# Sliding-window attention by pairs of heads, ahead of two MLPs, on one core of Trainium2

**Profile.** How to read it: one execution, slowest core, us unless ns; L and a number is a source line. 1 busy time by engine, 2 the same in 40 slices (tenths; PEclk the granted TensorE clock), 3 DMA queues, 4 the chain that set the end, 5 groups by cost and what they waited for, 6 DMA issues and landing times.

```text
span 540.8 us, 8442 instructions
## 1 busy us (share of the span) xinstructions
PE 526.2 (97%) x2694; PEld 447.6 (83%) x2694; DVE 332.4 (61%) x822; ACT 279.8 (52%) x605; POOL 144.0 (27%) x213
## 2 busy tenths in 40 slices
PE   7799989999999999999999999999999999999997
PEld 5798979999778888888888888888888888888886
DVE  5789986997667865544434353434458865656651
ACT  4687876888434343534343444343436654455541
POOL 3857774777099990000000000000000000000000
PEclk9989998999999999999999999999999999999999
DMA  5577761320430000000000000000000000000001
GB/s 124 146 235 227 237 213 49 96 65 0 171 142 0 0 0 1 1 0 0 0 0 0 1 0 0 0 0 0 1 0 1 21 36 23 19 19 19 19 19 58
DMA packets 8338, 26.32 MB, mean 49 GB/s; under 512 B 1408, under 2 KB 3456, under 8 KB 7040
## 3 DMA queue, kind: packets, MB, share of 16 engines
q1 hardware_dynamic: 8320, 26.09, 15.3%
HBM read 22.94 MB, written 3.15 MB: 48 GB/s over the span
## 4 chain that ended last, share of the span: by engine, by line
PE 76%; POOL 11%; issue 6%; DVE 3%; DMA 2%; ACT 1%; DVEq 0%; SPq 0%; POOLq 0%; ACTq 0%
PE ps L1104 24%; PE ps L1089 23%; PE ps L1139 12%; PE ps L1118 12%; POOL probs L430 7%; POOL v_lo L456 2%; POOL sink_probs L426 2%; PE ps L1125 2%; DMA k_sb<-in_k_t 1%; PE ps L979 1%; PE ps L1030 1%; ACT probs L519 1%; PE ps L986 1%; DMA limits_raw<-in_limits 1%; DVE act_hi L865 0%
## 5 line engine op out<-in xcount | busy, mean ns | idle before, releaser
L865 DVE CAST act_hi<-act_sq 128x512 fp32r<-128x512 f32 x48 | 26.2, 545 | 121.3 <-ACT act_sq L594 121.3
L589 ACT ACTIVATE ps<-ps 128x512 f32<-128x512 f32 x48 | 28.0, 583 | 137.9 <-PE ps L1089 137.9
L1089 PE MATMUL ps<-x_hi,w_in_hi 128*128 128x512 f32 x192 | 75.1, 391 | 0.0
L1104 PE MATMUL ps<-act_hi,w_out_hi 128*128 128x512 f32 x192 | 74.8, 390 | 0.1
L1089 PE MATMUL ps<-x_lo,w_in_hi 128*128 128x512 f32 x192 | 74.7, 389 | 0.0
L1104 PE MATMUL ps<-act_lo,w_out_hi 128*128 128x512 f32 x192 | 74.7, 389 | 0.0
L1104 PE MATMUL ps<-act_hi,w_out_lo 128*128 128x512 f32 x192 | 74.7, 389 | 0.0
L1089 PE MATMUL ps<-x_hi,w_in_lo 128*128 128x512 f32 x192 | 74.7, 389 | 0.0
L979 PE MATMUL ps<-k_sb,q_sb 128*128 128x128 f32 (+5 forms) x256 | 54.5, 351 | 6.8 <-DMA k_sb<-in_k_t 6.1
L430 POOL TENSOR_TENSOR probs<-probs,row_inv 128x256 f32<-128x256 f32 (+2 forms) x80 | 50.5, 656 | 35.4 <-DVE row_inv L762 35.4
L979 PEld LDWEIGHTS ps<-k_sb,q_sb 128*128 128x128 f32 x256 | 43.5, 204 | 12.1 <-issue 6.4
(11 more groups left out here) (111 smaller groups left out, 1053.8 us busy)
## 6 DMA issues: line engine op xcount, KB each, us to landing
w_in_raw<-in_w_in SPq DMA_DIRECT2D x4, 1024.0 KB, 7.3
w_out_raw<-in_w_out SPq DMA_DIRECT2D x4, 1024.0 KB, 7.5
v_raw<-in_v SPq DMA_DIRECT2D x16, 224.0 KB, 2.5
k_sb<-in_k_t SPq DMA_DIRECT2D x16, 216.0 KB, 4.2
q_sb<-in_q_t SPq DMA_DIRECT2D x16, 192.0 KB, 3.8
out<-out_sb SPq DMA_DIRECT2D x12, 256.0 KB, 2.0
w_in_raw<-in_w_in SPq DMA_DIRECT2D x1, 2048.0 KB, 7.6
w_out_raw<-in_w_out SPq DMA_DIRECT2D x1, 2048.0 KB, 12.1
```

Of the source, the lines that this page charges most:

```text
L589: nc.scalar.activation(ps[:, H_BANK + u, :], ps[:, H_BANK + u, :], ACT.Relu).then_inc(relu_done, 1)
L865: dve.tensor_copy(act_hi[:, u, :], act_sq[:, u, :]).then_inc(act_hi_done, 1)
L1089: last = mm(ps[:, H_BANK + u, :], w[:, u, c, :], x[:, c, t * TILE1:(t + 1) * TILE1], start=(c == 0 and m == 0), stop=(c == DC - 1 and m == 2))
L1104: last = mm(ps[:, Y_BANK + c, :], w[:, u, c * P:(c + 1) * P], a[:, u, :], start=(first and m == 0), stop=(final and m == 2), skip_group_ch ...
```

**Timings so far.**

| what | value |
|---|---|
| runs | 536.48, 537.35, 539.86 us; median 537.35 |
| profiled execution, first to last instruction | 540.8 us |
| PE busy | 526.2 us, 97% of the span |
| DVE, ACT, POOL busy | 332.4, 279.8, 144.0 us |
| mean granted TensorE clock | 0.994 of 2.4 GHz |
| DMA | 26.32 MB, mean 49 GB/s |

**Computes.**

```python
scores = scale * np.matmul(q, k.transpose(0, 1, 3, 2))      # scale = 1/sqrt(64)
keep = (pos[None, :] < n_sink) | ((rel >= 0) & (rel < window))   # 4 sinks, window 128
scores = np.where(keep, scores, -1e9)
scores = scores - np.max(scores, axis=-1, keepdims=True)
a = np.exp(scores)
a = a / (np.sum(a, axis=-1, keepdims=True) + 1e-09)
attn = np.matmul(a, v)                 # (2, 8, 768, 64)
x = attn as (1536, 512)
h = np.maximum(x @ w_in, 0.0)          # 512 x 2048
x = h * h @ w_out                      # 2048 x 512
h = x @ w2_in                          # 512 x 1024
e = np.exp(h - max(h)); sm = e / (sum(e) + 1e-9); solu = h * sm
out = ((solu - mean) / np.sqrt(var + 1e-6) * g_ln) @ w2_out
```

**Modification.** Only the attention changes, with the loads that feed it:

- **Scores in two row tiles.** q and k of a pair are loaded together, head 0 in partitions 0 to 63 and head 1 in 64 to 127, with no padding. Each scores matmul has 64 rows; the two heads follow each other matmul by matmul and write different banks. The blocks are taken as pieces [0, 1], [2], [3], [4], [5] and groups of pieces (`GROUPS`); a piece fits one bank a head, two banks a head in turn.
- **`SINK_CAP`** goes from 32 to 16, `BAND` from 288 to 272.
- **Masks** are applied with negated sign, so that the minimum is the negated maximum itself and no negation follows; the result goes to `probs`, and the exponentials are taken **in place** with scale -1.
- **Sinks of both heads at once.** POOL gathers 2 heads x 4 blocks x 16 columns = 128 columns (`gather_sinks`), and one transposition turns them. `v_sinks` is a zero-filled tile with the sink rows of v on a block diagonal; four matmuls of 128 columns, full rows and columns, add both heads' sinks (`weigh_sinks`).
- **Values in plain fp32 in two column tiles.** `v_sb` holds v as loaded, 64 columns; head 0 writes partitions 0 to 63 and head 1 64 to 127 of the output banks. v_hi, v_lo, pt_hi, pt_lo and all that made them go; the turned probabilities are copied once, even units by ACT and odd ones by DVE.
- **SP.** One q and one k DMA a pair, and for v two DMAs and eight small ones of 16 rows x 64 columns for the sinks. `load_v(p)` waits for `pv_done` of pair p-2.
- **No loops over pairs**: the pairs are written out on every engine.

```diff
-SINK_CAP = 32
+SINK_CAP = 16
+PIECES = [[0, 1], [2], [3], [4], [5]]
+GROUPS = [[0], [1, 2], [3, 4]]
+NP, NG = len(PIECES), len(GROUPS)
...
 # SP
+            def load_v(p):
+                b = p % 2
+                for u in range(2):
+                    sp.dma_start(v_sb[:, b, u, :, :], v[2 * p + u, :, 0:QB, :]).then_inc(v_in[b], 16)
+                if p < 2:
+                    sp.wait_ge(sinks_zero, 1)
+                for u in range(2):
+                    for i in range(LATE):
+                        rows = HEAD_DIM * u + SINK_CAP * i
+                        sp.dma_start(v_sinks[rows:rows + SINK_CAP, b, i, HEAD_DIM * u:HEAD_DIM * (u + 1)],
+                                     v[2 * p + u, SINK_CAP * i:SINK_CAP * (i + 1), QB, :]).then_inc(v_in[b], 16)
...
+            def banded_loads():
+                load_w1(1)
+                for p in range(2, PAIRS):
+                    sp.wait_ge(scores_done, NP * (p - 1))
+                    load_qk(p)
+                    if p <= W1_PARTS:
+                        load_w1(p)
+                    sp.wait_ge(pv_done, p - 1)
+                    load_v(p)
...
 # POOL
+                for p in range(PAIRS):
+                    for k in range(NG):
+                        pool.wait_ge(inv_done, NG * p + k + 1)
+                        for n in GROUPS[k]:
+                            for i in PIECES[n]:
+                                scale_block(p, i)
+                    gather_sinks(p)
...
 # ACT
+                        for u in range(2):
+                            last = nc.scalar.activation(probs[:, b, u, cols], probs[:, b, u, cols], ACT.Exp, scale=-1.0,
+                                                        bias=neg_max[:, b, u, i:i + 1], accum_out=row_sum[:, b, u, i:i + 1])
...
+                for p in range(PAIRS):
+                    for m in range(NG):
+                        if m == 0 and p > 0:
                             x_high(p - 1)
+                        copy_turned(p, 2 * m)
+                        if p < LAST:
+                            exps(p + 1, m)
...
 # DVE
+                            last = dve.tensor_tensor_reduce(
+                                out=probs[:, b, u, BAND_AT[i]:BAND_AT[i] + BAND_WIDTH[i]],
+                                in0=ps[:, score_bank(g, u), start:start + BAND_WIDTH[i]], in1=mask[:, :],
+                                scale=-SCALE, scalar=-LOWEST, op0=ALU.add, op1=ALU.min, accum_out=neg_max[:, b, u, i:i + 1])
+                        last.then_inc(masked, 1)
...
+                for p in range(PAIRS):
+                    for m in range(NG):
+                        if m == 0:
+                            invert(p, 2)
+                        elif p < LAST:
+                            invert(p + 1, m - 1)
+                        if p < LAST:
+                            mask_group(p + 1, m)
+                        copy_turned(p, 2 * m + 1)
+                        if m == 0 and p > 0:
                             x_low(p - 1)
...
 # PE
+                    if n == 0:
+                        pe.wait_ge(qk_in[b], 16 * QK_LOADS * (p // 2 + 1))
+                    if g >= 2:
+                        pe.wait_ge(masked, QB * ((g - 2) // NP) + PIECES[(g - 2) % NP][-1] + 1)
+                    for i in PIECES[n]:
+                        start = BAND_AT[i] - BAND_AT[PIECES[n][0]]
+                        key = BAND * (max(i - 1, 0) // 2) + P * (max(i - 1, 0) % 2)
+                        for u in range(2):
+                            rows = slice(HEAD_DIM * u, HEAD_DIM * (u + 1))
+                            keys = k_sb[rows, b, :, :].rearrange("d g k -> d (g k)")
+                            last = mm(ps[:, score_bank(g, u), start:start + BAND_WIDTH[i]], q_sb[rows, b, i * P:(i + 1) * P],
+                                      keys[:, key:key + BAND_WIDTH[i]], start=True, stop=True)
...
+                    for u in range(2):
+                        mm(ps[HEAD_DIM * u:HEAD_DIM * (u + 1), X_BANK + col // HALF, col % HALF:col % HALF + size], v_sb[:, b, u, j, :],
+                           pt_sb[:, j, width * u + at:width * u + at + size],
+                           start=(j == 0 or (j == 2 and at == P)), stop=False, skip_group_check=True)
...
+                for k in range(NG):
+                    score_group(0, k)
+                score_group(1, 0)
+                for p in range(PAIRS):
+                    for m in range(NG):
+                        if m == 0 and p > 0:
+                            weigh_key(p - 1, 4)
+                            weigh_key(p - 1, 5)
+                            weigh_sinks(p - 1)
+                        turn_unit(p, 2 * m)
+                        turn_unit(p, 2 * m + 1)
+                        if m > 0:
+                            weigh_key(p, 2 * m - 2)
+                            weigh_key(p, 2 * m - 1)
+                        ahead = NG * p + m + NG + 1
+                        if ahead < MACROS:
+                            score_group(ahead // NG, ahead % NG)
+                        if p == LAST and m > 0:
+                            if m == 1:
+                                pe.wait_ge(masked, QB * PAIRS)
+                            hidden(0, 0, 0, range(2 * m - 2, 2 * m))
+                weigh_key(LAST, 4)
+                weigh_key(LAST, 5)
+                weigh_sinks(LAST)
+                hidden(0, 1, 1)
```

More of the change, by code:

```diff
@@ L292, in wait, with x_rows @@
         eng.wait_ge(semaphore, count)
-    QK_LOADS, V_LOADS = 2, 1
+    QK_LOADS = 2
+    V_LOADS = 2 + 2 * LATE
     WARM_UPS = 6
[L296 to L310, removed]
+    LAST = PAIRS - 1
+    MACROS = NG * PAIRS
+    def x_rows(p, part, half):
+        start = (p // DC) * SEQ + HALF * half
+        return part[:, p % DC, start:start + HALF]
     block = nc.Block()
@@ new lines, in banded_loads, with general_loads @@
+            def banded_loads():
[7 more added lines that the diff above has]
+                    load_v(p)
+            def general_loads():
+                load_w1(1)
+                for p in range(2, PAIRS):
+                    sp.wait_ge(gen_out, 2 * QB * (p - 1))
+                    load_qk(p)
+                    load_v(p)
+                    if p <= W1_PARTS:
+                        load_w1(p)
@@ L963, in _ @@
             mm = nc.tensor.matmul
-            def bank_scores(p, u, bank):
-                h = 2 * p + u
-                keys = k_sb[:, u, :, :].rearrange("d g k -> d (g k)")
-                if bank == 0:
-                    pe.wait_ge(qk_in[u], 16 * QK_LOADS * (p + 1))
-                if bank < 2:
-                    wait(pe, row_negmax, 2 * h - 1 + bank)
-                for i in range(QB):
-                    at, end = max(BAND_AT[i], 512 * bank), min(BAND_AT[i] + BAND_WIDTH[i], 512 * (bank + 1))
-                    if at < end:
-                        key = BAND * (max(i - 1, 0) // 2) + P * (max(i - 1, 0) % 2) + at - BAND_AT[i]
-                        last = mm(s_ps[:, at:end], q_sb[:, u, i * P:(i + 1) * P], keys[:, key:key + end - at], start=True, stop=True)
-                last.then_inc(scores_done, 1)
@@ new lines, in turn, with turn_unit @@
+            def turn(p, u, n, to, src):
+                at = to + (2 * P * u if n < QB - 1 else P * u)
+                return nc.tensor.transpose(ps[:, PT_BANK + n % 2, at:at + P], probs[:, p % 2, u, src:src + P], identity[:, :])
+            def turn_unit(p, n):
+                unit = UNITS * p + n
+                pe.wait_ge(probs_ready, (QB + 1) * p + min(n + 2, QB))
+                if unit >= 2:
+                    pe.wait_ge(pt_even if n % 2 == 0 else pt_odd, unit // 2)
+                for u in range(2):
+                    last = turn(p, u, n, 0, own_at(n))
+                    if n < QB - 1:
+                        last = turn(p, u, n, P, prev_at(n + 1))
+                if n == QB - 1:
+                    pe.wait_ge(probs_ready, (QB + 1) * (p + 1))
+                    sinks = sink_probs[:, p % 2, :, :, :].rearrange("p u i s -> p (u i s)")
+                    last = nc.tensor.transpose(ps[:, PT_BANK + n % 2, 2 * P:3 * P], sinks, identity[:, :])
+                last.then_inc(turned, 1)
```

502 lines of the change are left out of this document (167 added, 335 removed).

**Effect.**

| | runs | median us |
|---|---|---|
| before | 4, 536.48 to 541.20 | 538.61 |
| changed | 4, 512.81 to 518.31 | 514.85 |

A forecast was written before the change was run, and what follows sets the result against it. It saw PE, DVE and ACT all nearly full in the attention, with SP's queue taking over. The attention would end at 110 us instead of 139.7, 29.7 us off 537.35: forecast 508, 8 in 10 from 491 to 526.

The forecast's parts named there:

- What takes over: SP's queue: Attention loads: ten v DMA issues stand ahead of the next pair's q and k, setting a floor of 12.0 us a pair.
- The tiles run at once: Attention matmuls on PE: both heads' row and column tiles overlap, 8.3 us a pair; rival without overlap 18%, 524 us.
- PE's 9.5 us: PE's work in an attention pair: 8.3 us with both overlaps plus 1.2 for the ends of tiled groups.
- half a matmul alone at each end: Six tiled groups a pair on PE: half a matmul runs unpaired at each end, 0.2 us a group, 1.2 in all.
- The sum with no overlap: PE's work in an attention pair if neither row nor column tiles run at once: 13.2 us.
- my two bounds: PE's cost for each change of tile layout, some nine a pair: 0 to 0.17 us; the low end was taken.
- The sum, where it failed: Whole attention: pair 0 ends at 27.5 us, then 13.0, 12.5, three of 12.0, 8.7, 9.3 and 2.75; end at 110.
- clock falls behind every wait of the loop, but not lastingly: Rival for PE's clock in the attention: pairs of 13.5 to 14 us, 516 to 520 us in all; chance 8%.
- the loop: Attention cycle from `pv_done` through SP's issues, q and k landing and PE's work to the next `pv_done`: 12.0 us a pair.
- The ends: First and last parts of the attention: pair 0 ending at 27.5 us, pair 6 8.7, pair 7 9.3, `hidden(0, 1)` 2.75.
- Slower by the clock: Rival: waits leave PE at 1.2 GHz through the attention, 17.8 us a pair, 550 us in all; chance 4%.
- The engines bound: Rival: small DMAs issue faster, q and k come in time, an attention pair takes PE's 9.5 us, 493 us; chance 20%.

The follow-up runs named there:

- the same rows: Changed kernel with q and k issued ahead of v, head 1's scores computed from head 0's q and k in one row tile: 524.4 us.
- the same columns: Changed kernel with q and k issued ahead of v, both heads' value matmuls writing partitions 0 to 63, one column tile: 518.2 us.
- both: Changed kernel with q and k issued ahead of v, both heads' scores in one row tile and values in one column tile: 542.65 us.
- the heads apart: Changed kernel with q and k issued ahead of v, all head 0 matmuls before head 1's in score groups and two-block value groups: 515.65 us.
- masks first: Changed kernel with q and k issued ahead of v, DVE masking a score group before inverting row sums: 500.1 us.

**Why the prediction was right, and where it was short.**

- **What takes over: SP's queue.** Right in kind and size. Forecast 12.0 us a pair with k issued 5.25 us behind `pv_done`, landed at 9.45, and 2.6 us of PE behind it; measured 11.5 to 11.7, k issued at 5.0, landed 3.6 to 3.8 us later, and 2.65 us of PE. Reordering or merging the issues removed it.
- **The tiles run at once.** Right: the runs with the same rows, the same columns and both cost 19.3, 13.1 and 37.5 us (542.65 - 505.1). With the late rise of the clock taken off, which is 5 us of the first and 4.5 of the last, the overlap of both tiles is worth some 33 us, an estimate: nearly all of the 34 that the change had to give (538.9 to 505.1), and more than the 23.8 that it gave. What else the change removes (v_lo, pt_lo, high parts, zeros) only makes room on ACT, DVE and POOL.
- **PE's 9.5 us.** The sum was 0.3 short: with the masks out of the way a pair takes 9.82. One term had the right size for the wrong reason. I charged 0.2 us for "half a matmul alone at each end" of six tiled groups (1.2 us) and took changes of layout at nothing. There is no such half matmul: even with the heads apart a group took 1.12 us. What costs is the change of layout, at 0.15 us: nine are 1.35, which makes 9.65. The sum with no overlap, 13.2, comes to 14.55 with them, where that run's pair took 14.66. The rule of the Trainium skill that I weighed and put at the high end only (TensorEngine Tiling (Array Packing), Key Properties: switching the mode drains the engine) is the one that the trace bears out: each switch has a cost, near the upper of my two bounds (0 and 0.17). Whether it is a drain, the trace doesn't say.
- **The sum, where it failed.** The terms that were mis-sized are pairs 2 and 3: forecast 12.5 and 12.0, measured 13.93 and 16.29 in the profiled execution, 5.7 us together, while the attention ended 5.9 us later than forecast. The other terms nearly cancel: pair 0 and the pairs 1, 4 and 5 were 2.7 us too high together, the ends (below) some 3 us too low. The excess of the two pairs came with PE's waits of 1.88 and 3.47 us for k, after which the clock was near half. The first wait was longer than the 1.05 of a quiet pair since the eight small issues took 4.50 us instead of 3.67, the second also since k took 5.5 us to land instead of 3.8. The clock's part of the excess is 3.8 us. I had counted that as a rival of its own at 8% ("clock falls behind every wait of the loop, but not lastingly") and nothing of it in the sum; it came behind two of the loop's five waits. The run with a mean clock of 1.000 took 512.81, still 4.8 us over the forecast. Only the slowest run has a trace, so how the others divide their time is not shown. Why k landed late in that one pair isn't settled: the last megabytes of w1 had been issued 13 us before k was.
- **The ends.** Pair 0 ended at 25.9 instead of 27.5. Pair 6 took 10.3 us (91.80 to 102.09) instead of 8.7, pair 7 10.5 instead of 9.3: I took off the work of the score groups that are gone there, and counted no waits for masks (0.26 us, and as much inside the group) or for the last copies, which the timeline has at 0.65 and 0.67 us. `hidden(0, 1)` took 3.3 us (112.56 to 115.86) instead of 2.75.
- **Slower by the clock.** The rival didn't come: the mean clock is 0.983 at worst. In the pairs, tiled matmuls without waits leave it at full rate: a stretch of 40 us with no overlap and the pair of 9.82 us with masks first both have 1.00. Before the clock had risen it was otherwise: in the run with the same rows PE was busy without a pause from 6.17 to 18.84 us and still ran at half rate.
- **The engines bound** needed the loop out of the way. Even then ACT and DVE set waits through DVE's order of masks and inversions, 5 us in all, which the account of work by engine (8.3 of 9.5 us on DVE forecast, 7.5 of 9.82 measured) couldn't show.

**What to carry to other kernels.**

When a change lightens the engines, write down what stands in each DMA queue between two things that wait for each other: here ten short issues in front of q and k cost 10 us of the 34 that the change had to give. Where two halves of the array can work at once, count a pair of matmuls once (in the score groups the order of the heads made no difference), and add 0.15 us for each change between tiled and full layout. And put an engine's work that others wait for ahead of work for which it must wait itself.

**What the runs showed of the hardware.**

- Two fp32 matmuls of 64 rows in different row tiles, or with 64 columns in different column tiles, take the time of one: 1.12 against 2.03 us for eight of 272 columns, 1.02 against 1.87 for eight of 256.
- Program order between tiles isn't kept: the eight scores matmuls took 1.12 us with alternating heads and with one head after the other, and in the second case the sixth in order was the fourth to start. The last value group took 0.80 us both ways, but the group of twelve 1.29 instead of 1.07.
- A change of layout cost 0.15 us on PE: 0.30 for going from the full array to a row tile and back (1.20 against 1.50 us), 0.15 for one change less a pair between row tiles, column tiles and the full array (9.82 against 9.67).
- A DMA of 16 rows of 256 B costs SP as much as one of 400 KB: 0.46 us (3.67 for eight) against 0.42 and 0.43. Beside w1's megabytes the eight took 4.24 to 4.53.
- Two waits of PE, of 1.88 and 3.47 us, were each followed by a granted clock of 0.54 to 0.59 for 4 to 6 us. Waits of 1.05, 1.13 and 1.40 us were not (1.00 over the pair from 80.45 us, over 76.47 to 80.45 and over 34.30 to 38.56).
- With both heads' scores in one row tile, 12.7 us of fp32 matmuls of 64 rows without a pause (6.17 to 18.84 us) didn't bring PE to full rate: eight transpositions took 1.97 us at 18.84 and at 24.66, and 1.04 at 60.74. With the tiles of both heads at once, four took 0.66 at 14.47, which is full rate.
